# An attention and two MLPs on one core: the second MLP's weights split during the first one and kept in device memory

## The edit

The second MLP's pairs are no longer loaded and split in unit 5. In units 1 to 4, at steps 2 and 5 of each (counted from 0), one raw pair of `w2_in` and one of `w2_out` are split, the high parts into the buffer of the outputs (`y_sb`), the low parts in place over the raw ones, and all four parts are stored in device memory (`w7_dram`, `wo2_dram`). From unit 5 on, as soon as TensorE has used a pair of the first MLP for the last time, four transfers bring the new pair to its place; ScalarE and VectorE take no part in this. TensorE waits for the semaphores of those transfers, and the copies of an output to `y_sb` wait for the stores of the parts that lay there.

```diff
+        w2_hi = in_w("w2_hi", [P, NC, P], F32R, W_BYTES)
+        wo2_hi = in_w("wo2_hi", [P, 2, C], F32R, W_BYTES + 2 * TILE)
...
-        in_s = region("w2_stage", 8 * P * 4)
+        in_s = region("w2_stage", 8 * P * 4 + 2 * C * 4)
-        wo_raw = sb("wo_raw", [P, 2, C], F32)
+        w2_lo = in_s("w2_lo", [P, NC, P], F32R, 0)
+        wo_raw = in_s("wo_raw", [P, 2, C], F32, 8 * P * 4)
+        wo2_lo = in_s("wo2_lo", [P, 2, C], F32R, 8 * P * 4)
...
+        w7_dram = nc.dram_tensor("w7_dram", (PAIRS, 2, P, NC, P), F32, kind="Internal").ap()
+        wo2_dram = nc.dram_tensor("wo2_dram", (PAIRS, 2, P, 2, C), F32, kind="Internal").ap()
...
-        def wo_pair(s):
-            if s < PAIRS:
-                return s
-            n = s - (HALF - PAIRS) - 2
-            return PAIRS + n if 0 <= n < PAIRS else None
         def w2_pair(s):
-            n = s - (HALF - PAIRS) - 1
-            return n if 0 <= n < PAIRS else None
+            uu, p = divmod(s, PAIRS)
+            return 2 * (uu - 1) + (p == 5) if 1 <= uu <= 4 and p in (2, 5) else None
...
                 sp.dma_start(x_raw[:, 1, :, :], src[b + 1]).then_inc(x_in, 16)
-            def load_wo(n):
-                if n >= 1:
-                    sp.wait_ge(wo_split, n)
-                m, p = divmod(n, PAIRS)
-                sp.dma_start(wo_raw[:, :, :], wo_v[m][p]).then_inc(wo_in, 16)
+            wo_v = [w.rearrange("(h t p) n -> t p h n", h=2, p=P) for w in (w_out, w2_out)]
+            def load_wo(p):
+                if p >= 1:
+                    sp.wait_ge(wo_split, p)
+                sp.dma_start(wo_raw[:, :, :], wo_v[0][p]).then_inc(wo_in, 16)
             def load_w2(p):
-                sp.wait_ge(aw_split, 2 * NC)
                 if p >= 1:
-                    sp.wait_ge(w2_split, p)
+                    sp.wait_ge(w2_stored, 32 * p)
+                else:
+                    sp.wait_ge(aw_split, 2 * NC)
                 for kt in range(CT):
                     src = w2_in[kt * P:(kt + 1) * P, :].rearrange("p (h t c) -> t p h c", h=2, c=P)[p]
                     dst = w2_raw[:, 0:8:7, :] if kt == 0 else w2_raw[:, 1:3, :]
                     sp.dma_start(dst, src).then_inc(w2_in_ready, 16)
+            def load_wo2(p):
+                if p >= 1:
+                    sp.wait_ge(wo2_stored, 32 * p)
+                else:
+                    sp.wait_ge(wo_split, PAIRS)
+                sp.dma_start(wo_raw[:, :, :], wo_v[1][p]).then_inc(wo_in, 16)
+            def store_w2(p):
+                sp.wait_ge(w2_split, p + 1)
+                sp.dma_start(w7_dram[p, 0], w2_hi[:, :, :].bitcast(F32)).then_inc(w2_stored, 16)
+                sp.dma_start(w7_dram[p, 1], w2_lo[:, :, :].bitcast(F32)).then_inc(w2_stored, 16)
+                sp.wait_ge(wo2_split, p + 1)
+                sp.dma_start(wo2_dram[p, 0], wo2_hi[:, :, :].bitcast(F32)).then_inc(wo2_stored, 16)
+                sp.dma_start(wo2_dram[p, 1], wo2_lo[:, :, :].bitcast(F32)).then_inc(wo2_stored, 16)
+            def place_w2(p):
+                if p == 0:
+                    sp.wait_ge(w2_stored, 32 * PAIRS)
+                    sp.wait_ge(wo2_stored, 32 * PAIRS)
+                sp.wait_ge(p3_done, HALF - PAIRS + p + 1)
+                sp.dma_start(w7_hi[:, p, :, :].bitcast(F32), w7_dram[p, 0]).then_inc(w7_loaded[p], 16)
+                sp.dma_start(w7_lo[:, p, :, :].bitcast(F32), w7_dram[p, 1]).then_inc(w7_loaded[p], 16)
+                sp.wait_ge(g_used[G12], HALF - PAIRS + p + 1)
+                sp.dma_start(wo_hi[:, p, :, :].bitcast(F32), wo2_dram[p, 0]).then_inc(wo_loaded[p], 16)
+                sp.dma_start(wo_lo[:, p, :, :].bitcast(F32), wo2_dram[p, 1]).then_inc(wo_loaded[p], 16)
             def store_y(uu, n):
...
                 uu, p = divmod(s, PAIRS)
-                n = wo_pair(s)
-                if n is not None and n + 1 < 2 * PAIRS:
-                    load_wo(n + 1)
-                if s == HALF - 2 * PAIRS:
+                if s + 1 < PAIRS:
+                    load_wo(s + 1)
+                if s == PAIRS:
                     load_w2(0)
-                n = w2_pair(s)
-                if n is not None and n + 1 < PAIRS:
-                    load_w2(n + 1)
+                    load_wo2(0)
                 if p == 0 and uu >= 1:
                     store_y(uu - 1, 0)
                 if p == 1 and uu >= 1:
                     store_y(uu - 1, 1)
                 if p == PAIRS - 1 and uu + 2 < UNITS:
                     load_x(uu + 2)
+                n = w2_pair(s)
+                if n is not None:
+                    store_w2(n)
+                    if n + 1 < PAIRS:
+                        load_w2(n + 1)
+                        load_wo2(n + 1)
+                if HALF - PAIRS < s <= HALF:
+                    place_w2(s - 1 - (HALF - PAIRS))
             store_y(UNITS - 1, 0)
...
                 if uu == UPP:
-                    pe.wait_ge(w2_split, p + 1)
+                    pe.wait_ge(w7_loaded[p], 32)
                 if s >= 1:
...
                 pe.wait_ge(g_split[i], s + 1)
-                if i == G11 and (uu == 0 or uu == UPP):
-                    pe.wait_ge(wo_split, (uu // UPP) * PAIRS + p + 1)
+                if i == G11 and uu == 0:
+                    pe.wait_ge(wo_split, p + 1)
+                if i == G11 and uu == UPP:
+                    pe.wait_ge(wo_loaded[p], 32)
                 opens = i in (G11, G22) and p == 0
...
                 nc.scalar.activation(x_hi[uu % 2][:, c, 0:TB], x_source(c), ACT.Copy).then_inc(x_hi_ready, 1)
-            def high_wo(n):
-                act.wait_ge(wo_in, 16 * (n + 1))
-                if n >= PAIRS:
-                    act.wait_ge(g_used[G12], HALF - 2 * PAIRS + n + 1)
-                nc.scalar.activation(wo_hi[:, n % PAIRS, :, :], wo_raw[:, :, :], ACT.Copy).then_inc(wo_hi_ready, 1)
+            def high_wo(p):
+                act.wait_ge(wo_in, 16 * (p + 1))
+                nc.scalar.activation(wo_hi[:, p, :, :], wo_raw[:, :, :], ACT.Copy).then_inc(wo_hi_ready, 1)
             def high_w2(p):
+                act.wait_ge(y_out[0], 16 * (1 + p // 2))
+                if p >= 1:
+                    act.wait_ge(w2_stored, 32 * p)
                 act.wait_ge(w2_sums, 4 * p + 4)
-                act.wait_ge(p3_done, HALF - PAIRS + p + 1)
-                nc.scalar.activation(w7_hi[:, p, :, :], w2_raw[:, 0:NC, :], ACT.Copy).then_inc(w2_hi_ready, 1)
+                nc.scalar.activation(w2_hi[:, :, :], w2_raw[:, 0:NC, :], ACT.Copy).then_inc(w2_hi_ready, 1)
+                act.wait_ge(y_out[1], 16 * (1 + p // 2))
+                if p >= 1:
+                    act.wait_ge(wo2_stored, 32 * p)
+                act.wait_ge(wo_in, 16 * (PAIRS + p + 1))
+                nc.scalar.activation(wo2_hi[:, :, :], wo_raw[:, :, :], ACT.Copy).then_inc(wo2_hi_ready, 1)
             for c in range(NC):
...
                     act.wait_ge(y_out[n], 16 * uu)
+                if 1 <= uu <= 4:
+                    act.wait_ge((w2_stored, wo2_stored)[n], 32 * 2 * uu)
                 nc.scalar.activation(y_sb[:, n, :, :], ps[:, Y + 2 * n:Y + 2 * n + 2, 0:TB], ACT.Copy,
...
                         high_w2(w2_pair(s))
-                    if wo_pair(s) is not None:
-                        high_wo(wo_pair(s))
+                    if s < PAIRS:
+                        high_wo(s)
                     act.wait_ge(p2_done, s + 1)
...
                 low(x_lo[uu % 2][:, c, 0:TB], x_source(c), x_hi[uu % 2][:, c, 0:TB]).then_inc(x_split, 1)
-            def low_wo(n):
-                dve.wait_ge(wo_hi_ready, n + 1)
-                low(wo_lo[:, n % PAIRS, :, :], wo_raw[:, :, :], wo_hi[:, n % PAIRS, :, :]).then_inc(wo_split, 1)
+            def low_wo(p):
+                dve.wait_ge(wo_hi_ready, p + 1)
+                low(wo_lo[:, p, :, :], wo_raw[:, :, :], wo_hi[:, p, :, :]).then_inc(wo_split, 1)
             def low_w2(p):
                 dve.wait_ge(w2_hi_ready, p + 1)
-                low(w7_lo[:, p, :, :], w2_raw[:, 0:NC, :], w7_hi[:, p, :, :]).then_inc(w2_split, 1)
+                low(w2_lo[:, :, :], w2_raw[:, 0:NC, :], w2_hi[:, :, :]).then_inc(w2_split, 1)
+                dve.wait_ge(wo2_hi_ready, p + 1)
+                low(wo2_lo[:, :, :], wo_raw[:, :, :], wo2_hi[:, :, :]).then_inc(wo2_split, 1)
             for c in range(NC):
...
                         low_w2(w2_pair(s))
-                    if wo_pair(s) is not None:
-                        low_wo(wo_pair(s))
+                    if s < PAIRS:
+                        low_wo(s)
                     gate(s, G11, ps[:, BA, 0:TB])
```

More of the change, by code:

```diff
@@ L164, in attention_mlp_mlp @@
         w2_split = sem("w2_split")
+        w2_stored = sem("w2_stored")
+        wo2_hi_ready = sem("wo2_hi_ready")
+        wo2_split = sem("wo2_split")
+        wo2_stored = sem("wo2_stored")
+        w7_loaded = [sem(f"w7_loaded{p}") for p in range(PAIRS)]
+        wo_loaded = [sem(f"wo_loaded{p}") for p in range(PAIRS)]
         t_ready = sem("t_ready")
@@ L222, in _ @@
```

(1 more changed line is left out.)

## The program it belongs to

```python
qn = q / (norm(q, axis=1) + 1e-06);  kn = k / (norm(k, axis=1) + 1e-06)
a = softmax(kn.T @ qn / tau)                          # 256 x 256
x = v @ a
h = x @ w_in;   g = h * clip(h + 3, 0, 6) / 6;  x = g @ w_out      # first MLP
h = x @ w2_in;  r = max(h, 0);  g = r * r;      x = g @ w2_out     # second MLP
```

## Where the time went without the edit

| | before |
|---|---|
| median of 3 runs | 1091.07 us (1090.72 to 1092.83) |
| profiled execution, its time | 1091.1 us |
| profiled execution, its span | 1089.3 us |
| TensorE matmuls (PE), busy | 1056.6 us (97%), 4594 instructions |
| TensorE weight loads (PEld), busy | 868.6 us (80%) |
| VectorE (DVE), busy | 911.2 us (84%) |
| ScalarE (ACT), busy | 541.7 us (50%) |
| GpSimd (POOL), busy | 92.6 us (9%) |
| DMA traffic | 46.19 MB, mean 42 GB/s |
| mean granted TensorE clock | 0.992 of full speed |

### One profiled run, no edit

How to read it: one execution, slowest core, us unless ns; L and a number is a source line. 1 busy time by engine, 2 the same in 40 slices (tenths; PEclk the granted TensorE clock), 3 DMA queues, 4 the chain that set the end, 5 groups by cost and what they waited for, 6 DMA issues and landing times.

```text
span 1089.3 us, 12367 instructions
## 1 busy us (share of the span) xinstructions
PE 1056.6 (97%) x4594; PEld 868.6 (80%) x4594; DVE 911.2 (84%) x1411; ACT 541.7 (50%) x911; POOL 92.6 (9%) x87
## 2 busy tenths in 40 slices
PE   8979999999999999999897999999999999999998
PEld 7857888888888888887675888888888888888886
DVE  6898888888888888888997888888888888888785
ACT  6665556556556556555554444443443433434333
POOL 0120011010010010012122001001001001000000
PEclk9989999999999999999999999999999999999999
DMA  9510110010010010011212001001001001000000
GB/s 355 223 47 20 29 58 38 1 39 39 1 39 38 1 48 39 1 38 49 59 39 95 11 1 57 20 1 57 20 1 57 20 1 53 24 0 14 24 1 39
DMA packets 20653, 46.19 MB, mean 42 GB/s; under 512 B 1904, under 2 KB 10096, under 8 KB 20592
## 3 DMA queue, kind: packets, MB, share of 16 engines
q1 hardware_dynamic: 20592, 45.39, 11.5%
HBM read 33.05 MB, written 12.34 MB: 42 GB/s over the span
## 4 chain that ended last, share of the span: by engine, by line
PE 84%; DVE 12%; ACT 1%; DMA 1%; issue 1%; POOL 1%; SPq 0%; ACTq 0%; DVEq 0%
PE ps L384 27%; PE ps L385 27%; PE ps L386 27%; PE ps L369 4%; DVE g_lo L600 2%; DVE u L700 2%; DVE w_lo L600 1%; DVE x_lo L600 1%; DVE h L748 1%; DVE u L746 1%; DMA k_sb<-in_k 1%; DVE h L749 1%; DVE wo_lo L600 1%; DVE u L728 0%; DVE h L718 0%
## 5 line engine op out<-in xcount | busy, mean ns | idle before, releaser
L548 ACT ACTIVATE g_hi<-u 128x502 fp32r<-128x502 f32 x384 | 239.6, 624 | 399.5 <-DVE u L707 202.3
L385 PE MATMUL ps<-g_lo,wo_hi 128*128 128x502 f32 x768 | 300.4, 391 | 0.0
L386 PE MATMUL ps<-g_hi,wo_lo 128*128 128x502 f32 x768 | 299.9, 390 | 0.0
L384 PE MATMUL ps<-g_hi,wo_hi 128*128 128x502 f32 x768 | 298.9, 389 | 0.7 <-DVE g_lo L600 0.7
L384 PE MATMUL ps<-x_hi,w_hi 128*128 128x502 f32 x672 | 266.3, 396 | 23.6 <-DVE h L748 17.0
L600 DVE TENSOR_TENSOR g_lo<-u,g_hi 128x502 fp32r<-128x502 f32 x384 | 273.9, 713 | 14.7 <-ACT g_hi L548 14.5
L385 PE MATMUL ps<-x_lo,w_hi 128*128 128x502 f32 x672 | 264.5, 394 | 0.0
L386 PE MATMUL ps<-x_hi,w_lo 128*128 128x502 f32 x672 | 263.1, 391 | 0.0
L384 PEld LDWEIGHTS ps<-x_hi,w_hi 128*128 128x128 f32 x672 | 128.1, 191 | 57.8 <-DVE h L748 24.1
L384 PEld LDWEIGHTS ps<-g_hi,wo_hi 128*128 128x128 f32 x768 | 145.0, 189 | 32.8 <-DVE g_lo L600 1.9
L386 PEld LDWEIGHTS ps<-g_hi,wo_lo 128*128 128x128 f32 x768 | 145.1, 189 | 29.8
(11 more groups left out here) (80 smaller groups left out, 750.4 us busy)
## 6 DMA issues: line engine op xcount, KB each, us to landing
x_raw<-in_v SPq DMA_DIRECT2D x12, 502.0 KB, 4.3
y_dram<-y_sb SPq DMA_DIRECT2D x12, 502.0 KB, 2.8
x_raw<-y_dram SPq DMA_DIRECT2D x12, 502.0 KB, 4.0
out_y<-y_sb SPq DMA_DIRECT2D x12, 502.0 KB, 2.8
q_sb<-in_q SPq DMA_DIRECT2D x10, 512.0 KB, 11.1
k_sb<-in_k SPq DMA_DIRECT2D x10, 512.0 KB, 12.4
wo_raw<-in_w_out SPq DMA_DIRECT2D x16, 256.0 KB, 2.7
wi_raw<-in_w_in SPq DMA_DIRECT2D x4, 512.0 KB, 13.1
```

What stands on the lines that cost most here:

```text
L384: nc.tensor.matmul(dst, w_hi, m_hi, start=first, stop=False, skip_group_check=True)
L385: nc.tensor.matmul(dst, w_hi, m_lo, start=False, stop=False, skip_group_check=True)
L386: return nc.tensor.matmul(dst, w_lo, m_hi, start=False, stop=final, skip_group_check=True)
L548: nc.scalar.activation(g_hi[:, i, 0:TB], u[:, i, 0:TB], ACT.Copy).then_inc(g_hi_ready[i], 1)
```

## Forecast, written ahead of the run

The prediction took TensorE to bound the kernel through both MLPs, with VectorE's chain causing the loss in the middle. Its sum was 1091.1 - 17 + 10 = 1084 us, 1079 to 1089 in 8 of 10 cases.

## Measured

The edit saved 0.78% of the run time.

| | before | after |
|---|---|---|
| median | 1091.95 us (4 runs, 1090.72 to 1093.03) | 1083.49 us (4 runs, 1081.74 to 1084.72) |
| profiled execution, time and span | 1091.1 us, 1089.3 us | 1084.72 us, 1082.9 us |
| ratio after / before | | 0.9922, 95% interval 0.9902 to 0.9941 |

The account below looks back on a forecast made before the run.

Parts of the forecast that it names:

- these terms at 17 and 10 us: Middle: 17 us won where weights are exchanged; units 1 to 4: 10 us lost, eight splits at 1.25 us each.
- the middle would lose nothing: Weight exchange after the change: new transfers start seven steps before their pair is wanted, so no time is lost there.
- the prediction's own count of missing matmuls: 500 to 600 us: 358 matmuls start where a full stretch has 440; 82 x 100/440 = 18.6 us lost.
- VectorE's chain: Exchange steps: VectorE first forms two low parts, 1.00 and 0.60 us; a step takes 11.77 us, its matmuls need 10.2.
- transfers alone cannot delay a step: Exchange steps in the middle: transfers by themselves cannot delay a step; no separate time was given for them.
- the work would show again where it was moved to: Units 1 to 4: the two low-part operations run eight times ahead of TensorE's sum; most of each 1.6 us shows again.
- ScalarE's copies and the stores wait for nothing late: Splits in units 1 to 4: ScalarE's two copies and the stores wait for nothing late; no time was added for them.
- the price of one split: Units 1 to 4: 1.25 us for each of eight splits, as plain steps between them win back a few tenths.
- VectorE has almost no lead: Split steps of units 1 to 4: the exchange's first low part, alone in its step, made TensorE wait 1.00 us.
- its slower case: Units 1 to 4: each split costs 2.6 us, low part stretched to 1.88; eight give 20.8, time 1095 us; slower 0.05.

## Afterwards

### Why the prediction was right

The time fell from 1091.95 to 1083.49 us; 1084 was predicted, within 1079 to 1089. The main cause is a balance of two terms, read step by step from the profiled executions: the middle (the ten steps from unit 5 on in which the weights are exchanged) no longer splits weights and gives back 18.7 us, and the same splits, now two in each of units 1 to 4, cost 11.7 us there. The prediction had these terms at 17 and 10 us. Each was 1.7 us too small and the two errors cancel, so that the two terms are right in kind, while the closeness of the sum is partly luck.

That the middle would lose nothing was right. Ten steps there took 121.30 us before and 102.62 after, TensorE has no wait left from 500 to 620 us, and transfers of 147 GB/s beside it cost nothing that the trace shows. The gain of 18.7 us is what the prediction's own count of missing matmuls gave, 18.6; it chose 17, nearer to the 15.3 us of waits.

That VectorE's chain caused the loss in the middle was right, but not the whole. With VectorE's low parts of the exchanged weights all but left out of the kernel before, its middle fell by 7.7 us, and its exchange steps from about 11.8 to 10.7 to 11.1 us, not to the plain 10.25: ScalarE's two copies then led the chain. The prediction held that transfers alone cannot delay a step; but the chain of the longest one, 16.98 us, runs through a transfer of an input of 5.06 us, behind which GpSimd's sums of the last pair stood. With only GpSimd's order changed, so that these sums came first, it fell to 14.16 us and the middle by 2.2. The change took all three out of the middle at once, and with them the whole 18.7 us; what the copies and the rest of the longest step are worth by themselves was not measured.

That the work would show again where it was moved to was right. With VectorE's two low parts cut to one column each, and every load, copy, sum and store kept, units 1 to 4 fell from 339.9 to 331.5 us, against 328.2 before the change, and the kernel to 1075.35 us. So 8.4 of the 11.7 us are these two operations. The prediction said that ScalarE's copies and the stores wait for nothing late, and as far as the runs show that holds: with the low parts cut, the second split of a unit cost nothing any more (0.00 us in place of 0.58), though copies, sums and stores were all there. Of the 3.3 us that stayed, 1.6 lie at the first splits, where even the single column waited up to 1.04 us for a sum on GpSimd, and 1.7 in the first two steps of the units, for which the prediction had no term. There, 1.2 us are in unit 1 alone, and 0.8 of them came also in the kernel before with only GpSimd's order in unit 6 changed, which splits nothing in unit 1; the rest is open.

The step that was sized wrongly is the price of one split, put evenly at 1.25 us. The splits themselves came to 9.8 us, 1.22 on average, but none costs that: the first of a unit cost 1.9 us (TensorE waited 1.65) and the second 0.58 (it waited 0.32). Two errors of the prediction cancel in the average. It said that VectorE has almost no lead; it had read that in the second step of a unit, where a low part that held VectorE 1.00 us made TensorE wait 1.00. At the new places the lead, the time that VectorE was held less the time that TensorE waited, was 0.8 us at the first split and 1.3 at the second. And the first split meets a block sum on GpSimd, which holds VectorE's low part for 1.97 us in place of 1.08. The prediction knew that stretching (1.88 us in the middle) and kept it for its slower case, as something that would come to all eight splits; it came to four. With the block sum moved behind the second pair's sums, all eight low parts took 1.08 to 1.09 us and the wait at the first split of unit 2 fell to 0.78 us, as much as the low part had become shorter. What is left above 0.32 there is the smaller lead. Why it is smaller in the third step of a unit than in the sixth no run tested; the start of the unit may have used it up.

### What to carry to other kernels

When work is moved away from a place where an engine is the last to finish, price it again at its new place: measure the engine's lead in that very step, for the part of the insertion that is longer than the lead is what comes back. It pays to spread the work, since a single insertion can use the lead of the plain steps around it: 1.6 us of VectorE's time cost 0.58 us at the second split of a unit, while in the middle, with an insertion in every step, a step took about 1.5 us more. Before choosing the step, look at what the other engines run in it: a sum on GpSimd beside the first split made TensorE wait 0.87 us more, and moving that sum put it beside another operation in three units of four.

### What the runs showed of the hardware

An operation of VectorE that reads both its inputs from the on-chip memory (SBUF) doesn't run more slowly beside a sum on GpSimd that reads there too, it waits for its end. One column took 1.04 us beside a sum of 1.38 us, and 0.15 us without it; 896 columns took 1.97 us, ending 0.96 us after the sum, and 1.08 us without it. It goes the other way as well: a block sum of 1.27 us took 1.99 us where it started 0.87 us before the end of such an operation of VectorE. The Trainium skill, "SBUF — State Buffer", section "SBUF: two separate sides", says that VectorE with two SBUF inputs and a GpSimd instruction that reads SBUF share a pair of ports as an exclusive lock: whichever starts first has it for the whole instruction, and the other blocks. The traces agree: the one column started 0.36 us after the sum and ended 0.02 us after it.

After a wait of 4.5 us TensorE ran more slowly for a while. In the kernel before with the low parts cut, the windows after that wait show a granted clock of 0.51, near the lower of the two levels (1.2 of 2.4 GHz), and 11 matmuls in 4.6 us, then 1.00 and 44 in 9.7 us:

```profile
585.40:590.00 4.60, 4.59 (x11) 3.73 (x12) 3.94 (x7) 2.71 (x5) 0.00 (x0) 0.51 0.39 157
590.30:600.00 9.70, 9.70 (x44) 8.04 (x43) 7.27 (x13) 3.89 (x7) 0.00 (x0) 1.00 0.05 20
```

At the faster pace the 4.6 us hold 4.6 x 44 / 9.7 = 21 matmuls, so ten were lost, or 2.2 us. The waits of up to 1.67 us in units 1 to 4 left the clock at 1.00, and so did the wait of 2.8 us that was left in the longest step with GpSimd's order changed. In the kernel before as it was, the granted clock was 0.72 from 594 to 600 us, after its wait of 5.6 us; that is part of why the middle lost 18.7 us with 15.3 us of waits:

```profile
594.00:600.00 6.00, 5.59 (x18) 4.57 (x19) 5.34 (x10) 3.11 (x5) 0.00 (x0) 0.72 0.53 208
```
